# Local probabilities turned on VectorE and multiplied in 32-row tiles, in an attention and two-layer feed-forward kernel

## Chip, cores and metric

One Trainium2 chip, one core of it. The metric is the device time of one execution in microseconds, lower is better. The median of three runs of the kernel before is 897.14 us (896.2 to 898.72).

## What is computed

The inputs are q, k, v of shape (4, 8, 576, 64) and the weights of two feed-forward layers with 512 x 2048 and 2048 x 512 matrices; all f32. The attention is the sum of two parts, per batch and head:

```python
# pooled: groups of 4 positions averaged, plain softmax attention over 144, repeated 4 times
q_d, k_d, v_d = (a.reshape(B, H, Sd, 4, D).mean(axis=3) for a in (q, k, v))
out_up = np.repeat(sm_attn(q_d, k_d, v_d), 4, axis=2)
# local: each position attends to positions less than 4 away
mask = np.abs(pos[:, None] - pos[None, :]) < 4
attn = softmax(np.where(mask, scale * q @ k.T, -1e9))
x = out_up + attn @ v
# then, over 2304 tokens of 512: two layers
h = x @ w_in1;  x = (h * sigmoid(h)) @ w_out1
h = x @ w_in2;  x = elu(h) @ w_out2
```

## The kernel before

**Layers.** The tokens stay in SBUF as `x_all`. Layer 1 works in 8 tiles of 288 tokens, layer 2 in 6 tiles of 384. Each f32 product is made from f16 high and low halves, in three matmuls (`PARTS`). In layer 1 a tile has a hidden part, 16 steps f of 12 matmuls of 288 columns each (`pe_hidden`, L869), two PSUM banks in turn: ScalarE takes tanh (L879), VectorE gates (L896) and frees the bank, ScalarE writes the high half (L886), VectorE the low half (L906). Then comes the output part (`pe_out1`, L920): four column blocks of 16 x 3 matmuls. Layer 2 (L869 with 384 columns, L972) runs without attention.

**Attention.** A duo is two pairs of heads and half of the sequence of one batch; there are 16. Duos 0 and 1 are worked on ahead of the first tile (the opening), and the two duos of token tile t + 1 during tile t, for t from 0 to 6. Their steps are set by hand: a tile has 32 places (place f behind hidden step f, and 16 more, one behind each 12 matmuls of the output part), and the plans `STEADY` and `OPENING` (L513 to L519; the latter is for tile 0) list at which places each step of the first and second duo is put into the queue of its engine. Each engine works its queue in order; semaphores do the rest.

**Steps of a duo.** VectorE pools q and k (`dve_pool`, L351, L355) and v (`dve_v`, L498, L501). TensorE makes pooled scores (L259, 4 matmuls) and local scores (L279, 48 matmuls of 64 rows, 24 weight columns and 30 moving columns: 24 queries against their 30 keys, with queries of four parts of the sequence side by side in four groups of 32 partitions). VectorE takes maxima and masks (L385 to L403), ScalarE the exponential (L413, L421). The local exponentials are written into a zeroed band (`band_rows`) in which each row's 30 values lie at their place in a window of 78 keys. VectorE sums and takes reciprocals (L433 to L438), GpSimd normalises (L448). TensorE turns the probabilities: four transposes for each of two pooled pairs (L300), and 12 transposes of 128x78 in four sets for the local band (L305); ScalarE evicts each set (L457, L459). TensorE multiplies with the values: 8 matmuls for the pooled part (L325) and 16 of 78 rows and 72 moving columns for the local one (L340), in two halves. VectorE adds both parts into `x_all` (`dve_values`, L470, L480). SyncE loads v as windows of 78 rows in six DMAs per duo (`load_windows`, L1018).

**Opening.** TensorE, VectorE, ScalarE and GpSimd work on duos 0 and 1 while the first weights arrive. VectorE takes weight maxima (L638) and their joint maximum (L652), from which scales come; then weights (L681, L686) and tokens (L846, L837) are split and the first main matmul starts. `pe_keep_warm` (L508) puts idle matmuls between.

Of the kernel before, what the change touches and what calls it, by code (L numbers as in the profile page):

```python
# [23 lines left out]
ALU = mybir.AluOpType  # L24
ACT = mybir.ActivationFunctionType
# [31 lines left out]
SUBS = 3  # L57
QW = SUBS * QS
KV = QW + 2 * HALO
WINS = HALF // QW  # L60
GROUPS = WINS // 2 * SUBS
SETS = WINS
TURNS = DSTEPS + SETS
TAKES = DSTEPS + WINS // 2
QUAD = 32

# [9 lines left out]
def gated_kernel(nc, q_t, k_t, v_win, v_rows, w_in1, w_out1, w_in2, w_out2, out):  # L76
    with ExitStack() as ctx:
# [50 lines left out]
        v_loc = carve(region[3], 2, 2, WINS, P)  # L128
# [3 lines left out]
        turned_words = [carve(region[3], 2 * SP)]  # L132
        used[0] = FC * TILE1
# [10 lines left out]
        band = sb("band", [P, 2 * GROUPS * KV])  # L144
# [50 lines left out]
        turned_sb = sem("turned_sb")  # L195
        valued = sem("valued")
        o_used = sem("o_used")
# [39 lines left out]
        def nth(u, i):  # L237

            return STEPS * u + ((i + 1) % STEPS if u < 2 else i)

        mask_quads = s_sb[:, 0:4, :]
        MASK_DONE = 8
# [4 lines left out]
        def pe_scores(pe, u, i, hf):  # L247
            par, bank = u % 2, scores_bank(u, i)
            if i < DSTEPS:
                if i == 0:  # L250
# [3 lines left out]
                    if u in (1, 2):  # L254
                        pe.wait_ge(expd, nth(u - 1, DSTEPS - 1) + 1)
                c0 = BANK // 2 * i
                for h in range(2):
                    r = slice(HD * h, HD * h + HD)
                    mm = pe.matmul(psum[0:SPH, bank + h, c0:c0 + SP], q_pool[r, par, SPH * i:SPH * i + SPH],  # L259
                                   k_pool[r, par, i, :], start=True, stop=True)  # L260
                mm.then_inc(scored, 1)
# [6 lines left out]
            else:  # L268
                pe.wait_ge(expd, nth(u, DSTEPS - 1) + 1)
            for half in range(WINS // 2):  # L270
                for sub in range(SUBS):
                    g = SUBS * half + sub
                    for j in range(2):
                        for odd in range(2):
                            t0 = QW * (2 * half + odd) + QS * sub
                            qd = QUAD * (2 * j + odd)
                            for h in range(2):
                                r = slice(HD * h, HD * h + HD)
                                mm = pe.matmul(psum[qd:qd + QS, bank + h, KS * g:KS * g + KS],  # L279
                                               q_sb[r, par, HALF * j + t0:HALF * j + t0 + QS],  # L280
                                               k_sb[r, par, j, HALF * hf + t0:HALF * hf + t0 + KS],
                                               start=True, stop=True)
# [1142 lines left out]
```

## Time and profile before

| | us |
|---|---|
| median of the runs | 897.14 |
| the profiled execution | 895.84 |
| its span | 894.1 |
| TensorE busy, matmuls | 866.2 |
| VectorE busy | 480.1 |
| ScalarE busy | 410.9 |
| GpSimd busy | 50.1 |

The profile page lists busy time per engine, then the costliest groups of instructions by source line. Start and duration are in microseconds from the start of the span. Matmuls are pipelined, so a matmul's duration is longer than its distance to the next; the distance between starts is the cost. A matmul whose operands are f32 leaves two records, a transpose leaves one. Durations of VectorE instructions also overlap a little with the next one.

### The profile page before, as it was taken

Reading aid. Unit: us, or ns where it says so; the run is one execution under the profiler, and the core shown is the slowest. Engines: PE = TensorE matmul, PEld = TensorE weight load, DVE = VectorE, ACT = ScalarE, POOL = GpSimd, SP = SyncE. Lnnn points to the kernel's source line nnn. Section 1 sums busy time; section 2 is a strip of 40 time slices with the busy share of each in tenths; the row PEclk is TensorE's granted clock in tenths of the full one; section 3 lists DMA queues with packets and bytes.
Section 4 is the critical chain, followed back from the end, with each engine's and each line's share of the span. In section 5 each row is a group of like instructions: output and inputs, shape, how many; then the busy total and the mean of one; then the engine's idle time right before and its main releaser. Section 6 shows DMA issues by size and latency. Waiting matters only on the chain.

```text
span 894.1 us, 19717 instructions
## 1 busy us (share of the span) xinstructions
PE 866.2 (97%) x7901; PEld 584.9 (65%) x7901; DVE 480.1 (54%) x1122; ACT 410.9 (46%) x947; POOL 50.1 (6%) x75
## 2 busy tenths in 40 slices
PE   6798999999999999999999999999999999999998
PEld 4566778778777787787877865465564554554553
DVE  7688584473774665826625755175173272461540
ACT  3585355465553543624425564163262361451640
POOL 6102001010010010010100000000000000000000
PEclk9999999999999999999999999999999999999999
DMA  9803244315213122010000500000000000000000
GB/s 285 309 1 103 69 150 124 109 55 177 73 53 102 55 79 66 29 29 16 3 1 1 189 2 1 35 1 12 24 0 12 23 0 23 12 0 23 13 1 35
DMA packets 34253, 51.33 MB, mean 57 GB/s; under 512 B 2944, under 2 KB 17024, under 8 KB 34176
## 3 DMA queue, kind: packets, MB, share of 16 engines
q1 hardware_dynamic: 34176, 50.26, 16.9%
q8 instruction: 54, 0.88, 0.4%
q14 instruction: 23, 0.19, 0.1%
HBM read 45.53 MB, written 4.72 MB: 56 GB/s over the span
## 4 chain that ended last, share of the span: by engine, by line
PE 87%; DVE 6%; ACT 4%; issue 2%; DMA 0%; POOL 0%; SPq 0%; ACTq 0%; DVEq 0%
PE psum L869 36%; PE psum L972 21%; PE psum L920 20%; PE psum L305 2%; PE psum L340 2%; PE psum L279 1%; PE psum L325 1%; ACT prob L413 1%; DVE g_words L355 1%; DVE region L686 1%; ACT g_words L886 1%; PE psum L259 1%; PE psum L300 1%; PE psum L693 1%; DVE gs L896 1%
## 5 line engine op out<-in xcount | busy, mean ns | idle before, releaser
L869 PE MATMUL psum<-xs_words,region 128*128 128x288 f16 (+1 forms) x2688 | 390.6, 304 | 4.8 <-DVE gs L896 2.8
L869 PEld LDWEIGHTS psum<-xs_words,region 128*128 128x128 f16 x2688 | 260.2, 98 | 122.5 <-issue 5.9
L920 PE MATMUL psum<-g_words,region 128*128 128x288 f16 x1536 | 201.5, 286 | 1.9 <-DVE region L686 1.9
L972 PE MATMUL psum<-region,g_words 128*128 128x512 f16 x864 | 188.3, 379 | 0.0
L920 PEld LDWEIGHTS psum<-g_words,region 128*128 128x128 f16 x1536 | 147.9, 98 | 38.6 <-issue 2.3
L972 PEld LDWEIGHTS psum<-region,g_words 128*128 128x128 f16 x864 | 84.5, 98 | 100.2
L953 DVE TENSOR_SCALAR region<-region 128x384 f32<-128x384 f32 x96 | 34.5, 360 | 136.5 <-ACT region L944 136.5
L944 ACT ACTIVATE region<-psum,x_scl 128x384 f32<-128x384 f32 x96 | 55.8, 581 | 62.1 <-PE psum L869 62.1
L959 DVE SCALAR_TENSOR_TENSOR region<-region,x_scl 128x384 f32<-128x384 f32 x96 | 59.4, 618 | 11.7 <-ACT g_words L886 0.5
L981 ACT ACTIVATE region<-psum,x_scl 128x512 f32<-128x512 f32 x18 | 12.3, 681 | 111.0 <-PE psum L972 111.0
L906 DVE SCALAR_TENSOR_TENSOR g_words<-gs,g_words 128x288 f16<-128x288 f32 x128 | 60.7, 474 | 0.5 <-ACT g_words L886 0.5
L846 ACT ACTIVATE xs_words<-x_all,x_scl 128x288 f16<-128x288 f32 (+5 forms) x30 | 22.5, 798 | 76.6 <-DVE x_scl L825 76.6
L886 ACT ACTIVATE g_words<-gs 128x288 f16<-128x288 f32 x128 | 55.5, 434 | 1.5 <-DVE gs L896 1.3
L879 ACT ACTIVATE xs_words<-psum,x_scl 128x288 f32<-128x288 f32 x64 | 32.0, 500 | 46.7 <-PE psum L869 46.4
L906 DVE SCALAR_TENSOR_TENSOR g_words<-region,g_words 128x384 f16<-128x384 f32 x96 | 52.9, 551 | 0.0
L879 ACT ACTIVATE act<-psum,x_scl 128x288 f32<-128x288 f32 x64 | 32.0, 500 | 42.3 <-PE psum L869 42.1
L886 ACT ACTIVATE g_words<-region 128x384 f16<-128x384 f32 x96 | 50.2, 523 | 2.2 <-DVE region L959 2.2
L896 DVE SCALAR_TENSOR_TENSOR gs<-act,psum 128x288 f32<-128x288 f32 x64 | 29.0, 454 | 40.8 <-ACT act L879 39.0
L945 ACT ACTIVATE region<-psum 128x384 f32<-128x384 f32 x96 | 46.4, 483 | 0.0
L896 DVE SCALAR_TENSOR_TENSOR gs<-xs_words,psum 128x288 f32<-128x288 f32 x64 | 28.9, 452 | 26.7 <-ACT xs_words L879 26.4
L448 POOL TENSOR_TENSOR prob<-prob,xs_words 72x288 f32<-72x288 f32 x32 | 23.0, 720 | 328.7 <-DVE xs_words L438 328.7
L480 DVE TENSOR_TENSOR x_all<-psum,d_up 128x288 f32<-128x288 f32 x32 | 14.6, 456 | 34.5 <-PE psum L340 32.4
(107 smaller groups left out, 706.4 us busy)
## 6 DMA issues: line engine op xcount, KB each, us to landing
x_all<-in_w_out SPq DMA_DIRECT2D x16, 512.0 KB, 5.8
x_all<-in_w_in SPq DMA_DIRECT2D x16, 512.0 KB, 4.6
region<-in_w_out SPq DMA_DIRECT2D x10, 512.0 KB, 7.7
region<-in_k_t SPq DMA_DIRECT2D x8, 582.0 KB, 5.7
region<-in_q_t SPq DMA_DIRECT2D x16, 288.0 KB, 4.2
out<-region SPq DMA_DIRECT2D x18, 256.0 KB, 2.0
region<-in_w_in SPq DMA_DIRECT2D x8, 512.0 KB, 9.6
region<-in_v_rows SPq DMA_DIRECT2D x24, 144.0 KB
```

The lines of the kernel that those rows point to most:

```text
L448: pool.tensor_tensor(own, own, inv, ALU.mult).then_inc(normed, 1)
L869: mm = pe.matmul(dst, w[:, a, f // FG, c, P * (f % FG):P * (f % FG) + P], xs[:, b, c, :], start=(c == 0 and (a, b) == (0, 0)), stop=(c == ...
L879: act.activation(act1[f % 2], psum[:, h_bank1[f % 2], 0:TILE1], ACT.Tanh, scale=x_col(HINV)).then_inc(acted, 1)
L886: act.activation(g[:, 0, f, :], gs[:, f % 2, :], ACT.Copy, scale=HSHIFT / 2 if layer == 0 else 1.0).then_inc(g_hi, 1)
L896: dve.scalar_tensor_tensor(out=gs1[:, f % 2, :], in0=act1[f % 2], scalar=1.0, in1=psum[:, h_bank1[f % 2], 0:TILE1], op0=ALU.add, op1=ALU.m ...
L906: dve.scalar_tensor_tensor(out=g[:, 1, f, :], in0=gs[:, f % 2, :], scalar=HSHIFT / 2 if layer == 0 else 1.0, in1=g[:, 0, f, :], op0=ALU.mu ...
L920: mm = pe.matmul(dst, w_out1_parts[:, a, d, f, :], g1[:, b, f, :], start=(f == 0 and (a, b) == (0, 0)), stop=(f == FC - 1 and (a, b) == PA ...
L944: act.activation(act2[:, f % 2, :], src, ACT.Exp, scale=x_col(HINV)).then_inc(acted, 1)
L945: act.activation(rel2[:, f % 2, :], src, ACT.Relu, scale=HSHIFT).then_inc(acted, 1)
L953: dve.tensor_scalar(own, own, 1.0, 1.0, ALU.min, ALU.subtract).then_inc(elu_low, 1)
L959: dve.scalar_tensor_tensor(out=gs2[:, f % 2, :], in0=own, scalar=x_col(GSCL), in1=rel2[:, f % 2, :], op0=ALU.mult, op1=ALU.add).then_inc(h ...
L972: mm = pe.matmul(dst, g2[:, b, f, P * o:P * o + P], w_out2_parts[:, a, f, :], start=(f == 0 and (a, b) == (0, 0)), stop=(f == FC - 1 and ( ...
```

## The change

The local probabilities are kept compact, 12 groups of 32 columns (30 used) on 128 partitions (`prob_l`), no longer in a band. One VectorE transpose per duo turns each 32x32 block in place (`dve_turn`), so that the keys of 24 queries lie on 30 of 32 partitions. The 12 TensorE transposes and their four evictions go. The values are multiplied in tiles of 30 rows, 64 weight columns and 24 moving columns: 48 matmuls, 24 of them ahead of the pooled ones and 24 behind. v is laid out by 24-row steps of 30 rows, in eight DMAs. Scores of a duo are issued at one place, values at one place; local outputs use the banks `pt_bank` and `o_bank`, so the next turn waits for the take. In the opening and for tile 0 VectorE normalises instead of GpSimd. Both plans and the places of weight steps are set anew. The core of the diff:

```diff
-TURNS = DSTEPS + SETS
-TAKES = DSTEPS + WINS // 2
+GROUPS = HALF // (2 * QS)
+TURNS = DSTEPS
+TAKES = 3
...
         def pe_turn(pe, u, n):
-            i = min(n, LOCAL)
-            pe.wait_ge(normed, nth(u, i) + 1)
-            free = TURNS * u + n - (u < 2)
-            if free > 0:
-                pe.wait_ge(turned_sb, free)
+            pe.wait_ge(normed, nth(u, n) + 1)
+            if u == 1:
+                pe.wait_ge(turned_sb, n + 1)
+            elif u >= 2:
+                pe.wait_ge(turned_sb, TURNS * u + n)
+                if n == 0:
+                    pe.wait_ge(o_used, TAKES * u)
...
+        def pe_local_values(pe, u, j):
+            par = u % 2
+            for g in range(GROUPS):
+                for side in range(2):
+                    k0, c0 = QUAD * (2 * j + side), O_COL * j + QS * g
+                    for h in range(2):
+                        r = slice(HD * h, HD * h + HD)
+                        mm = pe.matmul(psum[r, pt_bank + side, c0:c0 + QS], v_loc[k0:k0 + KS, par, g, r],
+                                       turned_l[par][k0:k0 + KS, GROUPS * h + g, 0:QS], start=True, stop=True,
+                                       skip_group_check=True)
+            return mm
+
+        def pe_values(pe, u, hf):
+            par = u % 2
+            pe.wait_ge(v_in[par], V_LOADS * 16 * ((u >> 1) + 1))
+            pe.wait_ge(local_turned, u + 1)
+            pe.wait_ge(turned_sb, TURNS * u + TURNS)
+            if u:
+                pe.wait_ge(o_used, TAKES * u)
+            pe_local_values(pe, u, 0).then_inc(first_valued, 1)
+            for n in range(DSTEPS):
+                if hf == 0:
+                    pe.wait_ge(v_pooled, pair_of(u, par, n) + 1)
+                pe_pooled_values(pe, u, n)
+            pe.wait_ge(first_valued, u + 1)
+            pe_local_values(pe, u, 1).then_inc(valued, 1)
...
+        def dve_turn(dve, u):
+            dve.wait_ge(normed, nth(u, LOCAL) + 1)
+            if u >= 2:
+                dve.wait_ge(valued, u - 1)
+            dve.transpose(turned_l[u % 2][:, :, :], prob_l[:, :, :]).then_inc(local_turned, 1)
...
+        Plan = namedtuple("Plan", "scores stats exp recip turn evict local_turn values take pool")
+        STEADY = Plan(scores=[3, 13], stats=[3, 4, 4, 13, 13, 14], exp=[4, 6, 6, 14, 20, 20],
+                      recip=[6, 6, 6, 20, 20, 20], turn=[10, 11, 22, 24], evict=[10, 11, 21, 24],
+                      local_turn=[8, 24], values=[18, 25], take=[22, 26], pool=[1, 9])
+        OPENING = Plan(scores=[10, 16], stats=[10, 11, 11, 18, 19, 19], exp=[10, 13, 13, 16, 20, 20],
+                      recip=[12, 13, 13, 19, 22, 22], turn=[14, 15, 23, 24], evict=[14, 15, 22, 29],
+                      local_turn=[15, 24], values=[17, 26], take=[20, 31], pool=[5, 12])
-        V_AHEAD, V_OWN = {0: [28], 2: [17, 22], 4: [17, 22]}, {1: [1, 5, 12], 3: [4, 12], 5: [4, 12]}
+        V_AHEAD, V_OWN = {0: [28], 2: [16, 23], 4: [16, 23]}, {1: [0, 2, 18], 3: [2, 18], 5: [2, 18]}
...
             for r, i in steps_at(plan.recip, place, STEPS):
-                dve_recip(dve, base + r, i)
+                dve_recip(dve, base + r, IN_TURN[i])
+                if t == 0:
+                    normalise(dve, base + r, IN_TURN[i])
+            for r, _ in steps_at(plan.local_turn, place, 1):
+                dve_turn(dve, base + r)
...
-        V_LOADS = 6
+        V_LOADS = 8
...
-            for t in range(NT1 - 1):
+            for t in range(1, NT1 - 1):
                 for r in range(2):
-                    for i in range(STEPS):
-                        pool_norm(pool, 2 * t + 2 + r, i)
+                    for i in IN_TURN:
+                        normalise(pool, 2 * t + 2 + r, i)
```

## Rows read from the trace of the kernel before

**Rows 1.** Busy time, share of the span and instructions, from the page's first part.
```profile
PE 866.2 (97%) x7901; PEld 584.9 (65%) x7901; DVE 480.1 (54%) x1122; ACT 410.9 (46%) x947; POOL 50.1 (6%) x75
```

**Rows 2.** Chain that ended last, layer 1: start us, us, what.
```profile
109.54 1.29 PE psum L869 x9
...
409.65 4.41 PE psum L869 x36
...
468.63 23.52 PE psum L869 x192
...
515.89 31.20 PE psum L869 x192
```

**Rows 3.** Timeline of TensorE at the opening's end: start us, us, engine, line.
```profile
36.38 2.34 PE L508 MATMUL psum<-ident 128*128 128x256 f16 x10
40.29 4.50 PE L869 MATMUL psum<-xs_words,region 128*128 128x288 f16 x24 [1.57 <-DVE xs_words L837]
```

**Rows 4.** Timeline of TensorE in tile 2, interruptions and the main matmuls around them.
```profile
182.07 0.41 PE L300 MATMUL psum<-ident,prob 72*72 72x72 f32 x4
182.32 1.64 PE L869 MATMUL psum<-xs_words,region 128*128 128x288 f16 x12
...
193.53 0.71 PE L259 MATMUL psum<-g_words,q_pool 64*72 64x144 f32 x8
194.18 1.64 PE L869 MATMUL psum<-xs_words,region 128*128 128x288 f16 x12
...
195.98 1.63 PE L869 MATMUL psum<-xs_words,region 128*128 128x288 f16 x12
...
201.47 1.00 PE L279 MATMUL psum<-region 64*24 64x30 f32 x96
202.40 1.64 PE L920 MATMUL psum<-g_words,region 128*128 128x288 f16 x12
...
210.92 3.10 PE L920 MATMUL psum<-g_words,region 128*128 128x288 f16 x24
...
215.12 1.64 PE L920 MATMUL psum<-g_words,region 128*128 128x288 f16 x12
...
218.72 3.10 PE L920 MATMUL psum<-g_words,region 128*128 128x288 f16 x24
...
222.18 0.23 PE L340 MATMUL psum<-g_words,region 78*64 78x72 f32 x1
...
222.24 0.23 PE L340 MATMUL psum<-g_words,region 78*64 78x72 f32 x1
...
222.41 1.65 PE L920 MATMUL psum<-g_words,region 128*128 128x288 f16 x12
```

**Rows 5.** Groups by line and form: count, busy us, mean ns, idle before.
```profile
L403 DVE TENSOR_TENSOR g_words<-g_words,xs_words 128x360 f32<-128x360 f32 x16 | 8.6, 540 | 0.6
...
L459 ACT ACTIVATE region<-psum 78x288 f32<-78x288 f32 x16 | 6.4, 403 | 22.1 <-PE psum L305 19.7 <-PE psum L340 2.4
```

**Rows 6.** Timeline of VectorE in tile 0, a gate and a low half.
```profile
61.38 0.45 DVE L896 SCALAR_TENSOR_TENSOR gs<-act,psum 128x288 f32<-128x288 f32 x1
61.75 0.45 DVE L906 SCALAR_TENSOR_TENSOR g_words<-gs,g_words 128x288 f16<-128x288 f32 x1
```

**Rows 7.** Chain that ended last, in the opening.
```profile
12.11 1.26 DVE g_words L355
...
29.04 1.24 PE psum L340 x16
...
31.49 2.27 DVE w_max L638 x2
33.77 0.17 DVE w_top L652
```

**Rows 8.** DMA issues of the first weights: count, KB each, us to landing.
```profile
region<-in_w_in SPq DMA_DIRECT2D x8, 512.0 KB, 9.6
```

More of the change, by code:

```diff
@@ L267, in pe_scores @@
                     pe.wait_ge(masked, 1)
[L268 to L282, printed above, removed]
+            for g in range(GROUPS):
+                for j in range(2):
+                    for side in range(2):
+                        t0, qd = HALF // 2 * side + QS * g, QUAD * (2 * j + side)
+                        for h in range(2):
+                            r = slice(HD * h, HD * h + HD)
+                            mm = pe.matmul(psum[qd:qd + QS, bank + h, L_COL + KS * g:L_COL + KS * g + KS],
+                                           q_sb[r, par, HALF * j + t0:HALF * j + t0 + QS],
+                                           k_sb[r, par, j, HALF * hf + t0:HALF * hf + t0 + KS],
+                                           start=True, stop=True)
@@ L309, in turned_slot, with pe_pooled_values @@
             return prob_t[(TURNS * u + n) % 4]
-        def pe_values(pe, u, n, hf):
-            par = u % 2
-            if n < DSTEPS:
+        def pe_pooled_values(pe, u, n):
+            par, src, c0 = u % 2, turned_slot(u, n), DO_COL + SPH * n
+            for kh in range(2):
+                for h in range(2):
+                    r = slice(HD * h, HD * h + HD)
+                    c = SPH * (2 * kh + h)
+                    pe.matmul(psum[r, o_bank, c0:c0 + SPH], v_pool[0:SPH, par, n, kh, r],
+                              src[0:SPH, c:c + SPH], start=(kh == 0), stop=(kh == 1),
+                              skip_group_check=True)
@@ new lines, in dve_values @@
+        def dve_values(dve, u):
+            par, t0 = u % 2, (u >> 1) * HALF
+            dve.wait_ge(valued, u + 1)
+            if u >= 2:
+                dve.wait_ge(o_used, TAKES * (u - 1))
+            dve.tensor_scalar(d_up[:, par, :], psum[:, o_bank, DO_COL:DO_COL + SP], 1.0 / FACTOR, None,
+                              ALU.mult).then_inc(o_used, 1)
+            dve.wait_ge(o_used, TAKES * u + 1)
+            for j in range(2):
+                dst = x_all[:, 2 * par + j, t0:t0 + HALF].rearrange("p (a n f) -> p a n f", a=2, f=FACTOR)
+                own = psum[:, pt_bank:pt_bank + 2, O_COL * j:O_COL * j + HALF // 2].rearrange(
+                    "p a (n f) -> p a n f", f=FACTOR)
+                low = d_up[:, par, SPH * j:SPH * j + SPH].rearrange("p (a n) -> p a n", a=2)
+                dve.tensor_tensor(dst, own, low.unsqueeze(3).broadcast_to([P, 2, SPH // 2, FACTOR]),
+                                  ALU.add).then_inc(o_used, 1)
@@ L532, in pe_attention @@
                 pe_turn(pe, base + r, n)
-            for r, n in steps_at(plan.values, place, TAKES):
-                pe_values(pe, base + r, n, hf)
-            for r, i in steps_at(plan.scores, place, STEPS):
-                pe_scores(pe, base + r, i, hf)
-        V_AHEAD, V_OWN = {0: [28], 2: [17, 22], 4: [17, 22]}, {1: [1, 5, 12], 3: [4, 12], 5: [4, 12]}
+            for r, _ in steps_at(plan.values, place, 1):
+                pe_values(pe, base + r, hf)
+            for r, _ in steps_at(plan.scores, place, 1):
+                for i in range(STEPS):
+                    pe_scores(pe, base + r, i, hf)
+        V_AHEAD, V_OWN = {0: [28], 2: [16, 23], 4: [16, 23]}, {1: [0, 2, 18], 3: [2, 18], 5: [2, 18]}
         def dve_v_at(dve, t, place):
```

302 lines of the change are left out of this document (105 added, 197 removed).

## Prediction

> **What bounds the kernel now.** I read the page's busy shares first: TensorE is busy for 97% of the span, VectorE for 54% [rows 1]. Nothing that only relieves VectorE or ScalarE can shorten the span much; what counts is what stands in TensorE's queue, and the few stretches in which TensorE waits. Second, the chain that ended last, in order of time, gives the stages [rows 2]. The first layer's main matmuls start at 40.29 [rows 3]; token tile 0 lasts from there to 109.54 (69.25 us), tiles 1 to 6 from 109.54 to 468.63 (359.09 us, 59.85 each; tile 6 alone 58.98), tile 7, which carries no attention, 47.26 us, and from 515.89 the second layer, which the change does not touch. So two duos of attention cost a steady tile 59.85 - 47.26 = 12.6 us, and almost all of it is TensorE time between main matmuls. Third, the timeline of TensorE in tile 2 shows each interruption [rows 4]: main matmuls go on at 1.47 us per 12, so an interruption costs the distance between two starts of main matmuls, less 1.47 per 12.
>
> **Local turns (12 TensorE transposes per duo) disappear.** One set of three costs 195.98 - 194.18 - 1.47 = 0.33 us [rows 4]. Four per duo make 1.32 us; for the 12 duos of tiles 1 to 6 15.8 us off the path, for the two of tile 0 2.6. Their evictions on ScalarE (four per duo, 0.40 us each [rows 5]) go too, but ScalarE bounds nothing in the steady tiles and I count nothing for it.
>
> **Values.** Today they take two interruptions: 215.12 - 210.92 - 2.94 = 1.26 us (pooled and first half) and 222.41 - 218.72 - 2.94 = 0.75 us (second half), 2.01 per duo [rows 4]. Matmuls with f32 operands leave two records each. A local half holds 16 records, whose pairs start 0.06 us apart [rows 4], so 0.50 us at 31 ns a record; without it the first interruption is 0.76. The new local part is 48 matmuls, 96 records: 30 rows, 64 weight columns, 24 moving columns, in two lots around the pooled matmuls. No row shows that form. From below: the local scores are also 96 records of small tiles (64 rows, 24 weight columns, 30 moving) and last 202.40 - 201.47 = 0.93 us [rows 4], 10 ns a record. From above: 31 ns a record, 2.98 us. I take 1.25 us, 13 ns a record. It is nearer to the local scores, because the count of instructions and the short stream are theirs; the addition is for 64 instead of 24 weight columns, for four tiles at work within a lot where the scores have eight, and for filling twice. One more change of tile shape inside the burst I put at 0.12 us (the 0.33 less three transposes leaves almost nothing, a value burst's 0.75 - 0.50 leaves 0.25). New burst: 0.76 + 1.25 + 0.12 = 2.13 instead of 2.01, so +0.12 per duo; +1.4 for 12 duos, +0.25 for tile 0. Between its ends the whole edit is worth 0.2 us less than now to 1.85 us more, per duo.
>
> A rule of the Trainium skill speaks against this. The trace first: 96 records of local scores fit in 0.93 us [rows 4], 10 ns each. The Trainium skill, "TensorE: Matmul & The Clock Gate", section "Wait — 56ns, not 53.3ns?", says that start to start never drops below about 25 ns however small the matmul. By that rule the local values would be 2.4 us per duo and nearly the whole gain would be eaten; the trace speaks against it wherever tiles run side by side, and it would come out as the second rival below does.
>
> **Scores in one burst.** Today pooled scores cost 194.18 - 193.53 = 0.65 and local ones 0.93 [rows 4], in separate places. The matmuls remain; one entry is saved, 0.1 us per duo (an estimate from the leftover above; bounds 0 and 0.25). -1.2 for tiles 1 to 6, -0.2 for tile 0. The wait of the local scores for the exponentials of their own duo goes; what is late next is VectorE, which now gets both kinds of scores at once.
>
> **VectorE.** Added is one transpose of 128x384 per duo. The nearest row is a 128x360 pass at 540 ns [rows 5]; at the same rate per element 0.57 us, bounds 0.4 and 1.0. The take loses one small operation. In steady tiles this hides beside main matmuls, but placement matters. In the hidden part there are two h banks: VectorE's gate and low half take 0.37 us each, start to start [rows 6], 0.74 of a 1.47 us step, so about 0.7 us per step is free and some 1.2 us can be put in one place before TensorE waits. Even tiles: three reciprocals at place 6 (0.95 + 0.35 + 0.35 us), behind ScalarE's exponentials of the same place, make TensorE wait about 0.5 us. Odd tiles pool k (1.26 us [rows 7]) and q at places 1 and 9, with a v pair at 2, scores at 3 and their maxima at 3 and 4: I walk to waits of 1.9 us. Today's waits are what a tile takes over 47.26 and over its bursts, 2 x (0.65 + 0.93 + 0.50 + 1.32 + 2.01) = 10.8 (the 0.50 are two pooled turns, 182.32 - 182.07 each [rows 4]): 0.9 in tile 6, 1.8 on the mean. The walks, 0.5 and 1.9, come out near that; for VectorE's work lying closer together I allow a net +1.5 us over tiles 1 to 6, bounds -4 and +10 (a further 1.5 in each of seven tiles).
>
> The other side of a value burst is also a wait: the turn of the second duo now waits until the first duo's take has freed its two banks (values at place 18, turn at 22: 5.9 us of main matmuls between), and whoever is behind it is the main matmul stream. VectorE needs 1.3 us after place 18 for the take; it stays hidden, and would cost at most about 1 us a tile if VectorE were late.
>
> **POOL and SP.** Steady normalisation stays on GpSimd, contiguous instead of banded; nobody waits for it by more than before. v windows are 8 instead of 6 DMAs per duo and 720 instead of 624 runs of 512 B. The first weights are so issued later, but behind queues that are full for longer than that (a weight load takes a median of 9.6 us from issue to landing [rows 8]). I count 0 in the sum, and use it as the floor of the opening.
>
> **Opening, to 40.29.** Today TensorE sets it: turns and values run one behind another until 30.3, then VectorE takes the last weight maxima (31.49) and the joint maximum (33.77) [rows 7]. TensorE runs here at the lower of its levels: the last ten keep-warm matmuls of 256 columns take 2.34 us, at most 0.23 us each [rows 3], and 256 / 1.2 is 213 ns: 1.2 GHz, whatever the page's clock row reads there; main ones of 288 columns later take 1.47 / 12 = 122 ns [rows 2], 2.4 GHz. After the change VectorE sets it, as it now normalises and turns. Walk: k pool of duo 1 begins at 12.11 today and 1.5 us later then (0.54 + 2 x 0.43 for norms at that row's rate, 0.57 for the turn, less the gaps that they fill); k pool to 15.0, maxima 17.8, sums and norms 20.9, turn 21.4, take 22.6, five weight maxima 1.13 each (from 2.27 for two [rows 7]), part maxima 1.6, second take 1.25: joint maximum at 31.2 instead of 33.77. -2.6 us; at worst 0 (VectorE slower), at best -4.5, where I estimate that the landing of the last weight chunk becomes the floor. All behind it moves along.
>
> **Tile 0.** It has 69.25 us against 59.85: ten us of waits and of first main matmuls at the lower level. Turns and values give -2.6 + 0.25, scores -0.2. Norms on VectorE add 2 x 1.4 us and turns 1.1 where weight splits already keep it busy; ScalarE loses 3.2 us of evictions that TensorE waited behind. I let these cancel to -0.5. Together -3.1, bounds +1 and -6.
>
> **Sum.** Tiles 1 to 6: -15.8 + 1.4 - 1.2 + 1.5 = -14.1. Tile 0 -3.1, opening -2.6: -19.8 us. The profiled execution took 895.84 us (span 894.05, 1.8 around it): 876.0. The median of the runs, 897.14, stands 1.3 above it: 877.3 us.
>
> **Rivals.** (1) Slower: weight loads of 64 columns pace every matmul, at the 62 ns of a pair in today's values, so local values cost 2.98 us per duo. (2.98 - 1.25) x 16 = +27.7, 905 us. It decides from 1.25 + 19.8 / 16 = 2.5 us per duo, 26 ns a record, on. For it: 64 columns is the form of today's loads. Against: there the 72 moving columns, twice 30 ns, explain the 62 alone. The trace first: two loads of 64 columns and their streams fit in 62 ns [rows 4]. The same page of the Trainium skill, section "LDWEIGHTS (loading the stationary operand)", prices a load at columns / 1.2 ns, whatever its rows; by that a load is 53 ns, and if two of four tiles load at a time 96 of them take 2.6 us. 0.08. (2) The four tiles of a lot do not overlap: each record takes its own stream, 60 ns x 24 / 72 = 20 ns, and up to the 10 ns at which the scores' records follow each other: 20 to 30 ns, 2.4 us per duo in the middle, (2.4 - 1.25) x 16 = +18.4, 896 us, no change. Against it: the local scores' 96 records of 25 ns each would have taken 2.4 us too, and took 0.93. 0.06. (3) VectorE becomes the bound of the hidden parts: piled-up steps cost 1.5 us more in each of seven tiles, +10, 887 us. For it: it has up to 2.0 us of pooling in one place. Against: busy 54%. 0.14. Forecast: 0.72.
>
> **Numbers.** 877.3 us. Down: local values at 0.93 (-5), no new waits (-4), opening at its floor (-2): 866. Up: rival 3 and local values near 1.5: 891. That leaves out most of rivals 1 and 2 and small tails, under 2 in 10. About 0.3% (2.7 us) can be told from no change. Faster 0.86 (forecast and rival 3), same 0.06, slower 0.08.
>
> **What would show it.** L305 gone and a local value burst whose 96 records last 0.9 to 1.5 us; an even tile near 56.6 us, an odd one near 57.8; joint maximum near 31; main matmuls from about 37.7. Wrong if local values take over 2 us, if TensorE waits for the gate by more than 2 us a tile, or if the matmuls of 288 columns leave 122 ns between bursts.

## The result and the profile after

| | before | after |
|---|---|---|
| median of the runs, us | 897.88 (four runs, 896.2 to 898.72) | 888.09 (four runs, 887.65 to 889.35) |
| the profiled execution, us | 895.84 | 887.65 |
| its span, us | 894.1 | 885.9 |
| ratio after / before | | 0.9898, 95% interval 0.9884 to 0.9912 |

The kernel is faster by 1.0%: 9.8 us on the medians (their quotient is 0.9891, inside the interval), 8.2 on the profiled executions. The forecast was 19.8, so half of the gain is missing. The page of the kernel after begins:

```profile
PE 846.1 (96%) x8733; PEld 571.0 (64%) x8733; DVE 496.2 (56%) x1135; ACT 391.2 (44%) x883; POOL 40.0 (5%) x62
```

TensorE is busy for 20 us less than before [rows 1], but the span shrank by 8 only, so its idle time grew by 12: by 5.9 in the opening, 1.3 in tile 0 and 4.7 in tiles 1 to 6. The chain that ended last (start us, us, what) gives the stages as [rows 2] did:

```profile
108.68 1.29 PE psum L865 x9
...
460.47 23.52 PE psum L865 x192
...
507.73 31.20 PE psum L865 x192
```

The first main matmul starts at 42.38 (40.29 before), tile 0 lasts 66.30 us (69.25), tiles 1 to 6 351.79 (359.09), and tile 7 and the second layer as before. Differences: +2.1, -2.95, -7.3, 0. The forecast had -2.6, -3.1, -14.1, 0. So two stages missed, the opening by 4.7 and the steady tiles by 6.8, and tile 0 came out near the forecast.

**Steady tiles.** Timeline of TensorE in tile 6 of the kernel after (start us, us, engine, line, and idle time before):

```profile
408.75 0.71 PE L262 MATMUL psum<-g_words,q_pool 64*72 64x144 f32 x8
409.40 1.00 PE L278 MATMUL psum<-region 64*24 64x30 f32 x96
410.32 7.74 PE L865 MATMUL psum<-xs_words,region 128*128 128x288 f16 x60
418.76 3.11 PE L865 MATMUL psum<-xs_words,region 128*128 128x288 f16 x24 [0.69 <-DVE gs L892]
...
435.75 0.89 PE L325 MATMUL psum<-region 30*64 30x24 f32 x48
436.57 0.47 PE L313 MATMUL psum<-region 72*64 72x72 f32 x8
...
437.23 0.89 PE L325 MATMUL psum<-region 30*64 30x24 f32 x48
438.05 6.05 PE L916 MATMUL psum<-g_words,region 128*128 128x288 f16 x48
```

The 48 main matmuls before the scores start at 402.78, so without the scores the next would start at 402.78 + 48 x 0.1225 = 408.66; it starts at 410.32: 1.66 us for one burst of scores. By the same measure, scores that stood alone in the kernel before took 0.74 (pooled) and 1.02 us (local); from tile 0, where the last main matmuls ahead of them start at 60.44 and 66.30:

```profile
60.65 0.71 PE L259 MATMUL psum<-g_words,q_pool 64*72 64x144 f32 x8
61.30 3.11 PE L869 MATMUL psum<-xs_words,region 128*128 128x288 f16 x24
...
66.52 1.00 PE L279 MATMUL psum<-region 64*24 64x30 f32 x96
67.45 1.64 PE L869 MATMUL psum<-xs_words,region 128*128 128x288 f16 x12
```

Of each, 0.09 us passes between the end of the last main matmul's time and the first score. The second duo of a tile had its scores in one burst with values, and they added 0.64 and 0.92 us to it. A local lot (one of the two sets of 24 local value matmuls of a duo) takes 436.57 - 435.75 = 0.82, two 1.64 per duo. The value burst, from where the next main matmul would start (431.25 + 36 x 0.1225 = 435.66) to 438.05, is 2.39; before, 2.01.

From the starts of the single main matmuls I also worked out, for each tile, how much of it lies in bursts (two main matmuls with other ones between them: their distance less 0.1225) and how much in plain waits (nothing between them, distance above 0.14). A tile is counted here from its first main matmul, which can lie ahead of the piece that the chain shows, so tile 0 is 0.81 us shorter:

```
us              before                   after
tile    length  bursts  waits    length  bursts  waits
0        68.44   16.76   4.55     65.49   12.43   5.92
1        60.72   12.67   0.89     60.21   10.31   2.75
2        59.30   12.20   0.00     57.87    9.69   1.07
3        61.03   13.82   0.08     59.37   10.31   1.94
4        60.06   12.95   0.00     58.88   10.71   1.07
5        59.65   12.52   0.00     58.57   10.31   1.15
6        58.99   11.88   0.00     57.52    9.35   1.07
```

In tiles 1 to 6 bursts shrank by 15.4 us and waits between main matmuls grew by 8.1, from 1.0 to 9.05. Nearly all of them (14 of 15 in the profile) end with VectorE's gate, as the line at 418.76 shows; its idle time, 0.69, counts from the end of the last matmul, which is longer than its distance to the next, so the wait by starts is 1.07.

**Opening.** Timeline of VectorE in the kernel after:

```profile
12.13 0.74 DVE L440 TENSOR_TENSOR prob<-prob,xs_words 72x288 f32<-72x288 f32 x1
12.79 0.68 DVE L428 TENSOR_SCALAR xs_words<-xs_words 72x2 f32<-72x2 f32 x1
...
15.50 1.33 DVE L356 TENSOR_REDUCE g_words<-region 128x288 f32<-128x1152 f32 x1
...
24.06 0.82 DVE L470 TENSOR_TENSOR x_all<-psum,d_up 128x288 f32<-128x288 f32 x2
...
29.45 0.31 DVE L462 TENSOR_SCALAR d_up<-psum 128x144 f32<-128x144 f32 x1 [2.78 <-PE psum L325]
...
32.38 3.46 DVE L634 TENSOR_REDUCE w_max<-region 128x1 f32<-128x1024 f32 x3
35.87 0.16 DVE L648 TENSOR_REDUCE w_top<-w_max 128x1 f32<-128x8 f32 x1
```

The pool of k for duo 1 begins at 15.50 instead of 12.03, the first take ends at 24.8, then VectorE stands for 2.78 us in front of the second take, with four weight maxima queued behind it, and the joint maximum comes at 35.87 instead of 33.77 [rows 7]. TensorE meanwhile:

```profile
25.03 1.77 PE L325 MATMUL psum<-turned_l,region 30*64 30x24 f32 x48 [0.93 <-DVE x_all L470]
...
27.89 1.49 PE L325 MATMUL psum<-turned_l,region 30*64 30x24 f32 x48
36.09 0.79 PE L689 MATMUL psum<-ident,w_top 128*128 128x128 f32 x2 [6.71 <-DVE w_top L648]
...
42.38 3.21 PE L865 MATMUL psum<-xs_words,region 128*128 128x288 f16 x24 [1.56 <-DVE xs_words L833]
47.11 4.82 PE L865 MATMUL psum<-xs_words,region 128*128 128x288 f16 x36 [1.51 <-DVE gs L892]
```

### The profile page after: what moved, and what is told of

Its sections match the earlier page's. It is cut to its first block, busy times and chain, and to the rows that moved or that the text cites. A ratio compares the mean times of both kernels' runs of the same rounds, so it can differ in the third digit from the quotient of the medians.

```text
span 885.9 us, 21193 instructions
## 1 busy us (share of the span) xinstructions
PE 846.1 (96%) x8733; PEld 571.0 (64%) x8733; DVE 496.2 (56%) x1135; ACT 391.2 (44%) x883; POOL 40.0 (5%) x62
## 4 chain that ended last, share of the span: by engine, by line
PE 83%; DVE 10%; ACT 3%; issue 3%; DMA 1%; SPq 0%; DVEq 0%; ACTq 0%
PE psum L865 36%; PE psum L968 21%; PE psum L916 19%; PE psum L325 3%; DVE gs L892 1%; DVE region L682 1%; DVE xs_words L428 1%; PE psum L313 1%; PE psum L278 1%; DVE g_words L356 1%; DVE g_words L902 1%; DVE w_max L634 1%; PE psum L262 1%; ACT region L677 1%; PE psum L300 1%
## 5 line engine op out<-in xcount | busy, mean ns | idle before, releaser
L865 PE MATMUL psum<-xs_words,region 128*128 128x288 f16 (+1 forms) x2688 | 386.5, 303 | 12.3 <-DVE gs L892 10.1
L916 PE MATMUL psum<-g_words,region 128*128 128x288 f16 x1536 | 196.0, 286 | 1.2 <-DVE region L682 1.2
L902 DVE SCALAR_TENSOR_TENSOR g_words<-gs,g_words 128x288 f16<-128x288 f32 x128 | 57.9, 452 | 0.1
L931 ACT ACTIVATE x_all<-psum,x_scl 128x288 f32<-128x288 f32 x32 | 15.9, 497 | 68.9 <-PE psum L916 68.8
L833 DVE SCALAR_TENSOR_TENSOR xs_words<-x_all,x_scl,xs_words 128x288 f16<-128x288 f32 (+5 forms) x30 | 25.5, 858 | 10.7 <-ACT xs_words L842 10.7
```

The source lines that it names most:

```text
L865: mm = pe.matmul(dst, w[:, a, f // FG, c, P * (f % FG):P * (f % FG) + P], xs[:, b, c, :], start=(c == 0 and (a, b) == (0, 0)), stop=(c == ...
L902: dve.scalar_tensor_tensor(out=g[:, 1, f, :], in0=gs[:, f % 2, :], scalar=HSHIFT / 2 if layer == 0 else 1.0, in1=g[:, 0, f, :], op0=ALU.mu ...
L916: mm = pe.matmul(dst, w_out1_parts[:, a, d, f, :], g1[:, b, f, :], start=(f == 0 and (a, b) == (0, 0)), stop=(f == FC - 1 and (a, b) == PA ...
```

## The experiments

Each kernel is the one after the change with the edit shown. Ratios are to the kernel before on the same chip; its medians there were 895.97, 895.89 and 896.24 us for the three groups of runs. The kernel after ran in a group of its own, with 897.88 for the kernel before. The three runs in which matmuls of the local values are altered are single executions and stand outside the table.

| run | median us | ratio, 95% interval | first main matmul | tile 7 starts |
|---|---|---|---|---|
| after | 888.09 | 0.9898 (0.9884 to 0.9912) | 42.38 | 460.47 |
| maxima first | 886.95 | 0.9891 (0.9875 to 0.9908) | 39.98 | 459.71 |
| norms on GpSimd | 885.66 | 0.9886 (0.9870 to 0.9903) | 39.87 | 458.87 |
| spread reciprocals | 885.38 | 0.9880 (0.9863 to 0.9896) | 42.43 | 455.98 |
| maxima, chunks first | 885.31 | 0.9882 (0.9866 to 0.9899) | 40.51 | 457.69 |
| eight tiles | 882.02 | 0.9845 (0.9829 to 0.9862) | 42.89 | 455.05 |
| all but eight tiles | 880.74 | 0.9824 (0.9809 to 0.9839) | 39.05 | 453.84 |
| all five | 874.48 | 0.9758 (0.9741 to 0.9774) | 39.64 | 448.28 |

The intervals of the first four edits overlap that of the kernel after: their gains are read from the stages of one trace each. The eight tiles and the last two kernels lie clear of it. The start of the main matmuls is itself good to about 0.5 us: with the same opening it is 42.38, 42.43 and 42.89, or 39.98 and 40.51.

### What a local lot is made of: three runs

**A wider stream.** In `pe_local_values`:

```diff
-                        mm = pe.matmul(psum[r, pt_bank + side, c0:c0 + QS], v_loc[k0:k0 + KS, par, g, r],
-                                       turned_l[par][k0:k0 + KS, GROUPS * h + g, 0:QS], start=True, stop=True,
+                        mm = pe.matmul(psum[r, pt_bank + side, c0:c0 + QUAD], v_loc[k0:k0 + KS, par, g, r],
+                                       turned_l[par][k0:k0 + KS, GROUPS * h + g, 0:QUAD], start=True, stop=True,
```

> Each local value matmul streams 32 instead of 24 columns; the 8 more are overwritten or not read, the result is the same. Theory A, the loads of 64 weight columns pace a lot of 24 matmuls: it stays at 0.82 us start to start in tile 6. Rival B, the stream paces it (four tiles side by side, a fixed part and two passes of the columns): 16 cycles more per round of four records, 0.08 us more, 0.90 us. In the opening at the lower clock 1.42 under A, 1.58 under B.

Timeline of TensorE:

```profile
436.84 0.90 PE L325 MATMUL psum<-region 30*64 30x32 f32 x48
437.67 0.47 PE L313 MATMUL psum<-region 72*64 72x72 f32 x8
```

The lot takes 0.83, one run 888.77 us. A third more moving columns cost nothing, so the stream does not set the pace.

**One head instead of two.** The local part of the second head is left out:

```diff
-                    for h in range(2):
+                    for h in range(1):
```

> Local value matmuls are issued for the first head of each pair only, 12 instead of 24 in a lot, so one column tile is at work in each row group; the local part of the other head is left out of the output. A lot now runs in 12 rounds of four records, 58 ns apart (128 cycles). Theory A1, within a row group the loads of the two column tiles go one behind the other, 64 columns each: rounds of two records 27 to 30 ns apart, a lot of 0.40 to 0.47 us. Theory A2, every record takes 128 cycles in its own tile and tiles are independent: still 58 ns, a lot near 0.8 us. Rival, pace set by the number of instructions: half, near 0.4 too, which the run with wider or fewer weight columns tells apart.

```profile
439.61 0.88 PE L325 MATMUL psum<-region 30*64 30x24 f32 x24
440.42 0.47 PE L313 MATMUL psum<-region 72*64 72x72 f32 x8
```

Half the records, now in two tiles, and the same 0.81. So it is not a cost per record that adds up (theory A2); each record occupies its own tile, and the tiles work side by side. (The run took 891.47 us for another reason, below.)

**48 weight columns instead of 64.** 16 of a head's 64 output rows are left out:

```diff
-                        r = slice(HD * h, HD * h + HD)
+                        r = slice(HD * h, HD * h + 48)
```

> The local value matmuls load 48 columns of v instead of 64 (16 of the 64 output rows of each head are left out, so the output is not the reference's). It asks what the 58.4 ns of a round of four records is made of. Theory A, the round is the stay of one record in its own tile and doesn't depend on the size of what is loaded: the lot of 48 records stays at 0.81 to 0.83 us. Theory B, the round is two times the 64 loaded columns (128 cycles at 2.4 GHz): 96 cycles make 44 ns a round, the lot takes 0.60 to 0.67 us, and a value burst falls from 2.39 to about 2.05 us. The whole kernel: within 0.5 us of the change (A), or 3 to 5 us faster than it (B).

```profile
432.92 0.73 PE L325 MATMUL psum<-region 30*48 30x24 f32 x48
433.59 0.47 PE L313 MATMUL psum<-region 72*64 72x72 f32 x8
```

Theory B. The lot takes 0.67 instead of 0.82, tile 6 56.89 instead of 57.52 (four lots of 0.16). In this run and the one before, VectorE also clears the two local banks once in the opening, since parts of them are no longer written. In the single records, a round of four, one per tile, takes 58.4 ns with 64 weight columns and 44.8 with 48, three gaps of 6.7 and a pause: 64 / 1.2 = 53.3 and 48 / 1.2 = 40.0, and 5 ns on each. In the opening, at TensorE's lower level, a round takes 106.7 ns with 64 columns and 80 with 48. So a record takes its tile for two cycles per weight column at the lower level (128 and 96 cycles of 1.2 GHz), and for as many and 5 ns more at the higher one, independently of its neighbours. The Trainium skill, "TensorE: Matmul & The Clock Gate", section "LDWEIGHTS (loading the stationary operand)", prices a load at columns / 1.2 ns. At the higher level the rounds agree within 5 ns, and here four tiles are at it at a time.

### Eight tiles at work instead of four

If a tile is busy for 58 ns and TensorE takes a record every 7 to 8, four tiles leave it half idle. From duo 2 on the second half of the queries goes to the two hidden banks, free at that time, and both lots become one:

```diff
+        def local_bank(u, j):
+            return h_bank1[0] if u >= 2 and j else pt_bank
...
-                for side in range(2):
+                for j, side in [(j, side) for j in js for side in range(2)]:
...
+            if u >= 2:
+                pe.wait_ge(h_used, FC * ((u - 2) // 2 + 1))
+                pe_local_values(pe, u, (0, 1))
```

> For the fourteen duos behind the opening the two local lots of a value burst become one: the second half of the queries writes to the two hidden banks, free at these places, so that eight 32x64 tiles of TensorE take turns instead of four twice. Theory A (a record stays some 58 ns in its own tile and tiles don't disturb one another, the issue of a record takes 8.3 ns): a round of eight records takes 67 ns, 96 records take 0.80 to 0.95 us instead of 2 x 0.82, the value burst 1.6 to 1.75 us instead of 2.39, a tile of tokens 1.2 to 1.5 us less, the kernel 8 to 11 us less than the change: 877 to 880. Theory B (the weight load or another shared resource takes 14.6 ns for each record): 96 records still take 1.55 to 1.65 us, the burst 2.3 to 2.4, and the kernel is within 1 us of the change.

```profile
431.45 1.16 PE L329 MATMUL psum<-region 30*64 30x24 f32 x96
432.54 0.47 PE L313 MATMUL psum<-region 72*64 72x72 f32 x8
```

The 96 records take 1.09 instead of 2 x 0.82, the burst 1.83 (426.95 + 36 x 0.1225 = 431.36 to 433.19), a tile 1.1 less (tile 6 56.40). Theory A in kind, its size short of what was expected: after a first round of 79 ns, as with four tiles, rounds of eight take 58 ns, but behind 32 records comes a pause of 58 ns, and from there the starts lie 8 to 17 ns apart. The kernel gains 0.5 points of ratio, 4.8 us of 896, where 8 to 11 were expected. Between the profiled executions it is 5.4: 7.3 us in tiles 1 to 6, less 1.4 in tile 0 (66.91 against 65.49) and 0.5 at the start of the main matmuls. For the shared banks the last weight scale's spread now waits for the take (0.76 us in tile 0), but that is not what tile 0 lost. Up to the turn of the first duo it runs as in the kernel after, and so it does behind the second burst of scores; between them stands this (the second view is of windows: us, busy time and count of PE, PEld, DVE, ACT, POOL, then granted clock, DMA share, GB/s):

```profile
73.83 0.69 PE L300 MATMUL psum<-ident,prob 72*72 72x72 f32 x4 [2.28 <-DVE prob L453]
74.31 2.97 PE L880 MATMUL psum<-xs_words,region 128*128 128x288 f16 x12
```

```profile
70.00:76.00 6.00, 3.72 (x24) 2.54 (x24) 5.76 (x16) 5.72 (x17) 0.00 (x0) 0.80 0.00 0
```

The kernel after has the same wait, and its next 12 main matmuls last 1.64 us, with a granted clock of 1.00 in that window. So the 1.4 us come from the clock and not from the shared bank.

### The gate behind piled-up reciprocals

Timeline of VectorE ahead of the wait at 418.76 of the kernel after:

```profile
416.22 0.52 DVE L426 TENSOR_REDUCE xs_words<-prob_l 128x12 f32<-128x360 f32 x1
...
417.35 0.76 DVE L428 TENSOR_SCALAR xs_words<-xs_words 72x2 f32<-72x2 f32 x1
...
418.25 0.46 DVE L892 SCALAR_TENSOR_TENSOR gs<-xs_words,psum 128x288 f32<-128x288 f32 x1
```

and of GpSimd:

```profile
417.29 0.80 POOL L440 TENSOR_TENSOR prob_l<-prob_l,xs_words 128x360 f32<-128x360 f32 x1 [37.33 <-DVE xs_words L430]
```

Seven small instructions of place 6 stand for 2.0 us in front of the gate. One of them, 0.10 to 0.17 us elsewhere, takes 0.76 and ends at 418.11, with GpSimd's normalisation (417.29 + 0.80). The edit spreads them over places 5 to 7:

```diff
-        STEADY = Plan(scores=[3, 13], stats=[3, 4, 4, 13, 13, 14], exp=[4, 6, 6, 14, 20, 20],
-                      recip=[6, 6, 6, 20, 20, 20], turn=[10, 11, 22, 24], evict=[10, 11, 21, 24],
+        STEADY = Plan(scores=[3, 13], stats=[3, 4, 4, 13, 13, 14], exp=[4, 5, 6, 14, 20, 20],
+                      recip=[5, 6, 7, 20, 20, 20], turn=[10, 11, 22, 24], evict=[10, 11, 21, 24],
```

> In the steady plan only, the exponentials of the first duo stand at places 4, 5, 6 instead of 4, 6, 6 and its three reciprocals at 5, 6, 7 instead of 6, 6, 6. Theory A, the three reciprocals in one place delay the gate and make TensorE wait: the wait of 1.09 us in tile 6 (before the matmuls at 418.76) falls to 0.3 us or less, tile 6 takes 56.6 to 56.9 instead of 57.53 us, the kernel is 4 to 6 us faster. Rival B, the wait is only moved, because VectorE and ScalarE have no room in the hidden part: tile 6 within 0.3 us of 57.53 and the kernel within 1.5 us.

Tiles 1 to 6 take 58.79, 57.13, 58.87, 58.22, 58.06 and 56.86, together 4.5 us less; waits between main matmuls fall from 1.07 to 0.38 in even tiles. In the tiles that is theory A. The kernel as a whole gained less than the 4 to 6 us expected: 4.3 between the two profiled executions, 2.7 between the medians, 1.6 by the ratios. The profiled execution, 883.31, was the fastest of its runs (up to 886.22), and the others have no trace.

### The opening, in two ways

**Maxima ahead of the second take:**

```diff
             dve_part_max(dve, 0, 0)
+            dve_weight_max(dve, 0, 2)
+            dve_weight_max(dve, 0, 4)
             dve_values(dve, 1)
-            dve_weight_max(dve, 0, 2)
             dve_part_max(dve, 0, 1)
             dve_part_max(dve, 0, 2)
-            dve_weight_max(dve, 0, 4)
```

> Three weight maxima of VectorE (the chunks 2 and 4 besides 0) are queued ahead of the take of duo 1 in the opening. Theory A, the opening is late because VectorE stands in order before the second value burst (2.78 us idle) with maxima behind it: the idle time falls to about 0.5 us, the joint maximum comes at 33.5 to 33.7 instead of 35.87, the first main matmul near 40.1 instead of 42.38, the whole kernel about 2.2 us faster (ratio to the changed kernel 0.9975). Rival B, the landing of the weights or TensorE's chain sets the opening: joint maximum within 0.5 us of 35.87, no gain.

```profile
29.29 0.31 DVE L462 TENSOR_SCALAR d_up<-psum 128x144 f32<-128x144 f32 x1 [0.52 <-PE psum L325]
...
33.46 0.16 DVE L648 TENSOR_REDUCE w_top<-w_max 128x1 f32<-128x8 f32 x1
```

The idle time falls from 2.78 to 0.52, and the main matmuls and tile 1 (105.45 against 107.87) start 2.4 us earlier, as expected. But of this only 0.76 is left at tile 7, and the ratio moves by less than its interval: tile 2 gave 1.6 back (next section).

**Norms back on GpSimd, the turn behind the pool of duo 1:**

```diff
                 dve_recip(dve, 0, i)
-                normalise(dve, 0, i)
-            dve_turn(dve, 0)
             dve_pool(dve, 1, 0)
+            dve_turn(dve, 0)
...
-                normalise(dve, 1, i)
...
+                for i in IN_TURN:
+                    normalise(pool, r, i)
```

> The six normalisations of the opening go back to GpSimd, as before the change, and VectorE's transpose of duo 0 stands behind its pool of duo 1; nothing else is changed. Theory A (these multiplications on VectorE, together some 4 us, carry most of the opening's loss): the pool of duo 1 begins by 13.0 instead of 15.5, the joint maximum comes at 34.0 to 34.8 instead of 35.87, main matmuls start at 40.5 to 41.3 instead of 42.38, and the kernel is 0.5 to 2 us faster than the change (the later value burst and the order of the maxima still cost their part). Theory B (the order behind the second take alone sets the end of the opening): the start stays at 42.0 to 42.6 and the time within 0.5 us of the change. Above 42.6 it would be the handing over between GpSimd and VectorE that costs more than it saves.

```profile
12.17 1.34 DVE L356 TENSOR_REDUCE g_words<-region 128x288 f32<-128x1152 f32 x1
...
26.93 0.31 DVE L462 TENSOR_SCALAR d_up<-psum 128x144 f32<-128x144 f32 x1 [4.04 <-PE psum L325]
...
33.36 0.16 DVE L648 TENSOR_REDUCE w_top<-w_max 128x1 f32<-128x8 f32 x1
```

The pool begins at 12.17, main matmuls at 39.87: theory A, by more than it gave (40.5 to 41.3). The idle time before the second take grows to 4.04, so the order of the maxima is a cause of its own. Both edits together start the main matmuls at 39.05 and 39.64 in the two kernels that have them, at most 0.9 below either alone.

### A weight chunk behind the v windows

Where did tile 2 give back what the opening had gained? In the run with the maxima first, TensorE, and ScalarE just ahead of it:

```profile
213.84 0.89 PE L325 MATMUL psum<-turned_l,region 30*64 30x24 f32 x48 [1.66 <-ACT prob_t L454]
```

```profile
212.14 1.06 ACT L670 ACTIVATE x_all<-x_all 128x1024 f32<-128x1024 f32 x1 [4.19 <-DMA x_all<-in_w_out]
...
213.20 0.39 ACT L454 ACTIVATE prob_t<-psum 72x288 f32<-72x288 f32 x1
```

A weight sum waits 4.19 us for a chunk of weights, the eviction of the turned probabilities stands behind the sum, and the value burst behind the eviction. The chunk's load stands in SyncE's queue behind eight window loads, which wait for a whole value burst. In the kernel after the same wait is 2.58 (0.22 before) and its value burst only 0.1 us late (2.52 against 2.39). The edit:

```diff
+                    for c in range(SLOTS2, WCH - 1):
+                        wait_seen(sp, t + 1, c - SLOTS2)
+                        load_raw(t + 1, c)
                 load_windows(u, 0, hf)
-                    for c in range(SLOTS2, WCH):
-                        wait_seen(sp, t + 1, c - SLOTS2)
-                        load_raw(t + 1, c)
+                    wait_seen(sp, t + 1, WCH - 1 - SLOTS2)
+                    load_raw(t + 1, WCH - 1)
```

> As the run with the weight maxima first, and SyncE's queue in tiles 1 and 2 issues three of the four later weight chunks ahead of the v windows. Theory A (in tile 2 ScalarE's weight sum waits for a chunk that stands in SyncE's queue behind the windows, which wait for a whole value burst, and the turned probabilities and the value burst of place 25 wait behind that sum): the sum's wait falls below 1 us, tile 2 takes 57.6 to 58.1 us instead of 59.48, and the kernel is 1 to 2 us faster than the run with the maxima first: 885 to 886. Theory B (the wait of the value burst has another cause, such as the clock or the eviction itself): tile 2 stays at 59.2 to 59.8 us and the time at 886.5 to 887.5.

```profile
210.25 1.64 PE L916 MATMUL psum<-g_words,region 128*128 128x288 f16 x12
211.81 0.89 PE L325 MATMUL psum<-turned_l,region 30*64 30x24 f32 x48
```

No wait is left, and tile 2 takes 57.74 instead of 59.48: theory A. The median is 1.6 us below that of the maxima alone; by the ratios it is 0.8, within their intervals.

### Together

All five edits (the eight tiles from duo 4 on, so that tile 0 has no shared bank), and the same without the eight tiles. Their diffs are those above.

> All five edits together: maxima ahead of the second take, the norms of the opening on GpSimd, the spread reciprocals, three weight chunks ahead of the windows, and from tile 1 on one local lot in eight tiles (in tile 0 two lots as in the change). Theory A (the causes are separate and add up): 888.1 less 2.8 (maxima and chunks), less 3 to 4.5 (spread reciprocals), less 12 duos x 0.56 = 6.7 (one lot), less up to 1 (what the norms bring beyond the maxima, since both end in the same joint maximum) makes 873 to 876, and main matmuls start at 39.0 to 40.2. Theory B (tile 0 is paced by weight splits, which don't start earlier when the main matmuls do, so that the opening's gain is given back there): tile 0 takes over 66.5 us instead of 65.5 and the kernel 876 to 878.

> The same without the lot in eight tiles: maxima, norms, spread reciprocals, chunks. Theory A (additive): 880 to 883, so 6 to 7.5 us slower than all five, which is what the eight tiles are worth (12 duos x 0.56). Theory B (the eight tiles' gain depends on the other edits, since a shorter value burst also moves the take and the next scores): the difference between the two is below 5 or above 8.5 us.

874.48 and 880.74 us, both as theory A has them. The difference is 6.3, beside the 6.7 that 12 duos x 0.56 give, but part of that is luck: between the profiled executions tiles 1 to 6 differ by 7.5 us, and tile 0 and the opening take 1.9 back. The faster kernel is 2.4% below the kernel before and 12.5 us (1.4 points of 896) below the change; its five runs lie between 873.29 and 877.17. Its tile 0 takes 67.14 us where the other's takes 65.85, though both have the same work there. Theory B of the first expectation named this sign, over 66.5 us, but not this cause: the first turn waits 2.3 us for VectorE's norm in both, and in one the clock falls behind it. Windows of the run with all five (columns as above), and then of the other:

```profile
70.00:73.00 3.00, 2.37 (x13) 1.67 (x14) 2.90 (x8) 2.53 (x6) 0.00 (x0) 0.64 0.00 0
```

```profile
70.00:73.00 3.00, 3.00 (x28) 2.51 (x29) 2.80 (x7) 2.94 (x7) 0.00 (x0) 1.00 0.02 2
```

## Why the prediction was right or wrong

- **The turns, right.** L305 is gone, and with it 1.32 us of TensorE per duo, 15.8 in tiles 1 to 6. VectorE's transpose takes 0.57 us, as estimated, and nobody waited for it.
- **"I take 1.25 us, 13 ns a record": mis-sized.** It is 1.64, 17 ns a record; the burst is 2.39 instead of 2.13. 12 x 0.26 = 3.1 us. The scores' form was the wrong neighbour in one point: by the price found above a tile loaded with 24 columns is free again after 24 / 1.2 + 5 = 25 ns, before its turn among eight comes; one with 64 among four is not. Rival 1's price of a load, 53 ns for a tile, was right but for 5 ns, and its consequence wrong: all four tiles of a lot load at once, so the records came at 17 ns each and not at 31. 24 rounds of 58.4 ns are 1.40 of the 1.64 us; the rest is the fill of two lots.
- **"One entry is saved, 0.1 us per duo": right for the first duo of a tile, wrong for the second.** Alone, pooled and local scores had taken 0.74 + 1.02, and take 1.66 in one place: 0.1 saved. The prediction priced them at 0.65 + 0.93, from the first score to the next main matmul, which leaves the entries out. But the second duo's scores had shared their bursts with values and added 0.64 + 0.92 there; a burst of their own costs them 0.1 more. Together 0.0 instead of -1.2 us.
- **"I allow a net +1.5 us" for waits in tiles 1 to 6: mis-sized, and the net hid two large terms.** Waits within bursts fell from 8.5 to 4.2 us. Before, 3.5 of them stood at the spreads of weight scales, which no longer wait, 2.8 at local turns, which are gone, and 1.3 at local scores, behind the exponentials. The waits at the gate rose from 1.0 to 9.05. Net +3.8, 2.3 more than allowed. The walk had 0.5 for an even tile and 1.9 for an odd one; the waits at the gate alone are 1.07 and 1.95 on the mean, beside 0 to 1.4 a tile at scores and turns. The largest of these is the turn of the second duo in tile 4, 1.2 us behind the take, which the walk had kept hidden. In the run with spread reciprocals tiles 1 to 6 took 4.5 us less by two lines of the plan. Together with the two terms above that is 6.6 of the 6.8 us.
- **The opening, "joint maximum at 31.2": wrong, by 4.7.** Two steps of the walk failed. The first take ended at 24.8 and not at 22.6: norms at "2 x 0.43" took 0.74 each for duo 0, and two additions to 72x2 numbers 0.69 and 0.68, where 0.45 and 0.16 are their times at 22 us. Each of these two additions ends when one of GpSimd's value additions ends, which now run at the same time. And the walk put five maxima and the second take in a row as if VectorE never waited, where 2.78 us of waiting for the second value burst lay between, with the maxima queued behind. At the lower level of the clock a local lot lasts 1.49 us there (27.89 above) and not 0.89, and the burst itself had waited 0.93 for the first take. The run with the maxima first gave back 2.4, that with the norms on GpSimd 2.5.
- **Tile 0, right in sum and by luck.** -2.95 against -3.1, though not by the steps given: the first 24 main matmuls ran at the higher level (3.21 us against 4.50 [rows 3]), and a wait of 1.51 for the gate came in its place. The norms on VectorE, let cancel in the sum, make TensorE wait 2.28 us at the first turn:

```profile
73.34 0.45 PE L300 MATMUL psum<-ident,prob 72*72 72x72 f32 x4 [2.28 <-DVE prob L440]
```

  The turns of the kernel before waited 0.59 and 1.25 us in tile 0, for ScalarE's evictions.
- **The rivals.** The first named the right pacer, the load of 64 columns, with too few tiles at it at a time, so its 27.7 us did not come. The second did not occur. The third, VectorE as the bound of the hidden parts, did so in part: 8 us of new waits at the gate, spread over all tiles, where it named 10.
- **"I count 0" for SyncE: right in the kernel after, but by luck of slack.** Its longer queue cost 0.1 us in the profiled execution and took back 1.6 of 2.4 us as soon as the opening came earlier.

## To carry to other kernels

Small matmuls in tiles of the array can be paced by the weight load of each tile, as these were, divided by the tiles that take turns: count the tiles first, and try spending banks to have more of them, though eight gave only a third less time than four. Two prices that are to be compared must be measured alike, both from where the next main matmul would start or both from the first small one. When work is taken from the engine that bounds, walk the next one's queue instruction by instruction at each place where it frees a buffer, including what it waits for: a net allowance hides the terms that can be mended. And look at queues that grew without cost (SyncE's here) before moving anything earlier.

## What was not expected of the hardware

- **Each of the two records of a small f32 matmul of 30x64 weights holds its tile for 58.4 ns, of 30x48 for 44.8, whatever its moving columns (24 or 32 with 64 weight columns),** and four tiles, for 32 records also eight, proceed side by side, with starts 6.7 ns apart within a round. The Trainium skill, "TensorE: Matmul & The Clock Gate", section "Wait — 56ns, not 53.3ns?", says that start to start never drops below about 25 ns, as weighed in the prediction. That is not the floor here: the starts lie 6.7 and on the mean 17 ns apart.
- **In long runs of eight tiles the starts slow down after 32 records,** from 7.8 ns on the mean for the first 32 to 10 for the other 64, with a pause of 58 ns between. The local scores of both kernels, also 96 records in eight tiles, have such a pause at the same place, of 79 and 81 ns. Its cause was not tried.
- **GpSimd's operations hold up even the smallest of VectorE.** At 417.35 in tile 6 (above), and in the opening. Timeline of GpSimd in the opening after:

```profile
10.92 0.95 POOL L478 TENSOR_TENSOR x_all<-x_all 72x256 f32<-72x256 f32 x1 [6.76 <-DMA x_all<-in_v_rows]
...
12.63 0.82 POOL L481 TENSOR_TENSOR region<-x_all 72x256 f32<-72x256 f32 x1
```

  They end at 11.87 and 13.45; VectorE's additions to 72x2 numbers, started at 11.21 and 12.79, end at 11.90 and 13.47. The Trainium skill, "SBUF — State Buffer", section "Who interferes with whom", calls this an exclusive lock on a shared pair of ports. The trace agrees, in these three places. The run with spread reciprocals shortened the gate's wait without ending this: a low half takes 0.93 there instead of 0.45 beside the same normalisation. No run took GpSimd's work away.
- **A wait can cost twice.** In the run with one head TensorE waited 2.87 us in tile 2, for the same late chunk, and the granted clock then fell:

```profile
212.00:216.00 4.00, 1.13 (x14) 0.76 (x12) 0.89 (x2) 1.96 (x4) 0.00 (x0) 0.93 1.00 344
216.00:220.00 4.00, 4.00 (x66) 3.67 (x64) 0.17 (x1) 3.19 (x7) 0.00 (x0) 0.50 0.93 308
```

  0.50 of 2.4 GHz is the lower level; its lots took 1.41 there instead of 0.82 (217.15 - 215.74), and tile 2 63.56 us. In the run with the maxima first a wait of 1.66 at the same place left the clock at 1.00. The wait for VectorE's norm in tile 0, 2.27 or 2.28 us, stands in all eleven kernels that have the change, one profiled execution each. Behind it the granted clock fell in four (the wider stream, 48 weight columns, eight tiles, all five edits) and stayed at 1.00 in seven; in two of them it cost tile 0 1.3 and 1.4 us. What decides between the two no run shows, and no edit took this wait away.
